# Seven block products in place of eight in the second ffn's first product, and one unrolled block for the whole program

### Which function is being tuned?

```python
x = np.ascontiguousarray(attn_out.transpose(0, 2, 1, 3)).reshape(B * S, H * D)   # 2304 x 512
h = x @ w_in                                        # 512 x 2048
x = (np.maximum(h, 0.0) + alpha * np.minimum(h, 0.0)) @ w_out      # 2048 x 512
h = x @ w2_in
g = np.where(h > 0.0, h, np.exp(np.minimum(h, 0.0)) - 1.0)
return g @ w2_out
```

### What was edited?

The 2304 tokens of the second ffn go in 3 pairs of tiles. With j over 8 pairs of chunks (chunk j and chunk j + 8), the four blocks h of 2 tiles by 2 chunks are computed together by Winograd's form of Strassen's scheme: seven block products (2 x 3 matmuls of 384 columns each) of sums of weight blocks and sums of token blocks, in place of eight. The sums of weights are made once by GpSimd, split into high and low parts, written to DRAM (`scratch`) during the first ffn's tiles 3 and 4 and read back, 256 KB for each block product, through a ring of 12 buffers, 168 times in all. The sums of token blocks are made by GpSimd for each pair of tiles. The seven products take turns on two PSUM banks (6 and 7), ScalarE copies the first, and VectorE adds the others up with that copy into the four blocks of h in SBUF. Then come min, exp, the joined last step and the split, per block. The second products of the four blocks of one j run behind the block products of the next. All loops over the tiles are unrolled into the one block, and the second block is gone (its removed code is not shown in full below).

```diff
+            NPR, HC, HK = 7, FC // 2, KC // 2
+            TILE_PAIRS = TILES // 2
+            LAST_J = TILE_PAIRS * HC
+            WOP = 2 * HK * P
+            RING = 12
+            UNITS_J = 4
+            TOK_HALF, FF_HALF = (0, 1, 1, 0), (0, 0, 1, 1)
+            t_sums = keep("t_sums", [P, 3, TG, HK, XW])
+            with ExitStack() as summing:
+                raw = keep("raw", [P, 2, 2, KC, P], F32, summing)
+                w_sums = keep("w_sums", [P, 5, HK, P], F32, summing)
+                parts = keep("parts", [P, NPR, 2, HK * P], F32R, summing)
+            ring = keep("ring", [P, RING, 2, HK, P], F32R)
+            w2_stage = keep("w2_stage", [P, 2, DM])
+            scratch = nc.dram_tensor("w2_in_parts", (HC, NPR, P, WOP), F32, kind="Internal").ap()
...
+            def x_block(t, p):
+
+                if p in (0, 1):
+                    return xT[:, 2 * t * TG:(2 * t + 1) * TG, HK * p:HK * (p + 1), :]
+                if p in (3, 4):
+                    k = HK * (p - 3)
+                    return xT[:, (2 * t + 1) * TG:(2 * t + 2) * TG, k:k + HK, :]
+                return t_sums[:, {2: 0, 5: 1, 6: 2}[p], :, :, :]
...
+            def split_block_hi(act, t, p):
+                if p in T_COUNT:
+                    act.wait_ge(t_done, 4 * t + T_COUNT[p])
+                if t:
+                    act.wait_ge(p_done, NPR * (HC * t - 1) + p + 1)
+                else:
+                    act.wait_ge(g1_done, (TILES - 1) * FC + (XOP * (p % X_OF + 1) + DM - 1) // DM)
+                act.activation(x_op(p)[:, 0, :, :].rearrange("p k (g q) -> p k g q", g=TG),
+                               x_block(t, p).rearrange("p g k q -> p k g q"), ACT.Copy).then_inc(xop_hi_done, 1)
+
+            def split_block_lo(dve, t, p):
+                dve.wait_ge(xop_hi_done, NPR * t + (p if t else FIRST_POSITION[p]) + 1)
+                dve.tensor_tensor(x_op(p)[:, 1, :, :].rearrange("p k (g q) -> p k g q", g=TG),
+                                  x_block(t, p).rearrange("p g k q -> p k g q"),
+                                  x_op(p)[:, 0, :, :].bitcast(F32).rearrange("p k (g q) -> p k g q", g=TG),
+                                  ALU.subtract).then_inc(xop_split, 1)
...
+            def bank_p(J, p):
+                return ps[:, 6 + (J + p) % 2, 0:TOK]
+
+            def product(pe, J, p):
+                t, s = J // HC, NPR * J + p
+                if J == 0 and p < 2:
+                    pe.wait_ge(g_done, (TILES - 1) * FC + FC - 1 + p)
+                elif p == 2:
+                    pe.wait_ge(copy_done, J + 1)
+                else:
+                    pe.wait_ge(add_done, NAD * J + p - 2 + (p < 2))
+                if J % HC == 0:
+                    pe.wait_ge(xop_split, NPR * t + (p if t else FIRST_POSITION[p]) + 1)
+                pe.wait_ge(ring_loaded[s % RING], 16 * (s // RING + 1))
+                for k in range(HK):
+                    last = three(pe, bank_p(J, p), (ring[:, s % RING, 0, k, :], ring[:, s % RING, 1, k, :]),
+                                 (x_op(p)[:, 0, k, :], x_op(p)[:, 1, k, :]), k == 0, k == HK - 1)
+                last.then_inc(p_done, 1)
...
+            def unit_product(pe, n, s):
+                J, i = n // UNITS_J, n % UNITS_J
+                t, j = J // HC, J % HC
+                chunk, bank = HC * FF_HALF[i] + j, TS * TOK_HALF[i] + s
+                if s == 0:
+                    pe.wait_ge(u_split, n + 1)
+                    pe.wait_ge(w2_split, chunk + 1)
+                if j == 0 and i < 2:
+                    if t:
+                        pe.wait_ge(out_copied, 2 * TS * (t - 1) + (bank + TS) % (2 * TS) + 1)
+                    elif bank < KC:
+                        pe.wait_ge(y_copied, (TILES - 1) * KC + bank + 1)
+                b, toks = n % NG, slice(s * P, (s + 1) * P)
+                last = three(pe, ps[:, bank, 0:DM], (common[:, b, 0, toks], common[:, b, 1, toks]),
+                             (w_hi[:, 1, chunk, :], w_out_lo[:, chunk, :]), j == 0 and i < 2, j == HC - 1 and i >= 2)
+                if s == TS - 1:
+                    last.then_inc(u2_done, 1)
+                elif j == HC - 1 and i >= 2:
+                    last.then_inc(out_done, 1)
...
+            def copy_h(act, J):
+                act.wait_ge(p_done, NPR * J + 1)
+                act.activation(h_parts[:, 0, :], bank_p(J, 0), ACT.Copy).then_inc(copy_done, 1)
+
+
+            SUMS = ["C11", "U", "V", "C12", "C22", "W", "C21"]
+            NAD = len(SUMS)
+            P0, U, V, W = (h_parts[:, n, :] for n in range(4))
+            C11, C12, C22, C21 = (h_units[:, n, :] for n in range(UNITS_J))
+            TERMS = {"C11": (1, P0, C11), "U": (2, P0, U), "V": (3, U, V), "C12": (4, V, C12), "C22": (5, V, C22),
+                     "W": (5, U, W), "C21": (6, W, C21)}
...
+            def min_h(dve, n):
+                J, i = n // UNITS_J, n % UNITS_J
+                dve.wait_ge(add_done, NAD * J + SUMS.index(UNIT_NAMES[i]) + 1)
+                if n >= 2:
+                    dve.wait_ge(elu_done, n - 1)
+                dve.tensor_scalar(lows[:, n % 2, :], h_units[:, i, :], 0.0, None, ALU.min).then_inc(min_done, 1)
+
+            def exp_h(act, n):
+                act.wait_ge(min_done, n + 1)
+                act.activation(lows[:, n % 2, :], lows[:, n % 2, :], ACT.Exp).then_inc(exp_done, 1)
+
+            def elu_h(dve, n):
+                dve.wait_ge(exp_done, n + 1)
+                dve.scalar_tensor_tensor(out=h_units[:, n % UNITS_J, :], in0=lows[:, n % 2, :], scalar=-1.0,
+                                         in1=h_units[:, n % UNITS_J, :], op0=ALU.add, op1=ALU.max).then_inc(elu_done, 1)
+
+            def unit_hi(act, n):
+                act.wait_ge(elu_done, n + 1)
+                if n >= NG:
+                    act.wait_ge(u2_done, n + 1 - NG)
+                act.activation(common[:, n % NG, 0, :], h_units[:, n % UNITS_J, :], ACT.Copy).then_inc(u_hi_done, 1)
+
+            def unit_lo(dve, n):
+                dve.wait_ge(u_hi_done, n + 1)
+                dve.tensor_tensor(common[:, n % NG, 1, :], h_units[:, n % UNITS_J, :],
+                                  common[:, n % NG, 0, :].bitcast(F32), ALU.subtract).then_inc(u_split, 1)
...
+            BEHIND = [1, 2, 1, 2, 2, 2, 2]
+            COPIES_BEHIND = {5: [0, 1], 6: [2, 3]}
+
+            SPLITS_BEHIND = {1: 0, 2: 1, 3: 2, 4: 3}
+            LATE_SPLITS = {0: 4, 1: 5, 2: 6}
+
+            def splits_behind(J, p):
+
+                if J % HC == HC - 1 and J + 1 < LAST_J and p in SPLITS_BEHIND:
+                    return [(J // HC + 1, SPLITS_BEHIND[p])]
+                if J and J % HC == 0 and p in LATE_SPLITS:
+                    return [(J // HC, LATE_SPLITS[p])]
+                return []
...
+                def load_parts(s):
+                    if s >= RING:
+                        sp.wait_ge(p_done, s - RING + 1)
+                    sp.dma_start(ring[:, s % RING, :, :, :].bitcast(F32).rearrange("p w k f -> p (w k f)"),
+                                 scratch[s // NPR % HC, s % NPR, :, :]).then_inc(ring_loaded[s % RING], 16)
...
+                for J in range(LAST_J):
+                    behind = 0
+                    for p in range(NPR):
+                        product(pe, J, p)
+                        for n in range(behind, behind + BEHIND[p]):
+                            if J == 0:
+                                second_product(pe, TILES - 1, *LAST_SECONDS[n])
+                            else:
+                                unit_product(pe, UNITS_J * (J - 1) + n // TS, n % TS)
+                        behind += BEHIND[p]
+                for n in range(UNITS_J * TS):
+                    unit_product(pe, UNITS_J * (LAST_J - 1) + n // TS, n % TS)
...
+                for J in range(LAST_J):
+                    n = UNITS_J * J
+                    for p in range(NPR):
+                        if p == 0 and J:
+                            elu_h(dve, n - 1)
+                            unit_lo(dve, n - 2)
+                        elif p == 1:
+                            if J:
+                                unit_lo(dve, n - 1)
+                            add_h(dve, J, "C11")
+                            min_h(dve, n)
+                        elif p == 2:
+                            elu_h(dve, n)
+                            add_h(dve, J, "U")
+                        elif p == 3:
+                            unit_lo(dve, n)
+                            if J == 0:
+                                g_lo_part(dve, TILES - 1, FC - 1)
+                            add_h(dve, J, "V")
+                        elif p == 4:
+                            add_h(dve, J, "C12")
+                            min_h(dve, n + 1)
+                        elif p == 5:
+                            elu_h(dve, n + 1)
+                            add_h(dve, J, "C22")
+                            min_h(dve, n + 2)
+                            add_h(dve, J, "W")
```

(223 more changed lines are left out.)

339 lines of the change are left out of this document (233 added, 106 removed).

### Where does the old version spend its time?

How to read it: one execution, slowest core, us unless ns; L and a number is a source line. 1 busy time by engine, 2 the same in 40 slices (tenths; PEclk the granted TensorE clock), 3 DMA queues, 4 the chain that set the end, 5 groups by cost and what they waited for, 6 DMA issues and landing times.

```text
span 974.5 us, 15347 instructions
## 1 busy us (share of the span) xinstructions
PE 960.0 (99%) x5759; PEld 909.4 (93%) x5764; DVE 489.6 (50%) x940; ACT 302.8 (31%) x719; POOL 204.2 (21%) x235
## 2 busy tenths in 40 slices
PE   8999999999999999999999999999999999999998
PEld 6999999999999989999999989899899999998997
DVE  6876556555565535444454464443444443434432
ACT  6853233333333221121121132232322322323322
POOL 3899922222220300000018840000000000000000
PEclk9999999999999999999999999999999999999999
DMA  7755521222210101000004410000000000000000
GB/s 171 163 153 138 149 51 40 51 51 52 51 29 23 28 14 44 1 0 0 0 0 129 129 44 1 1 32 0 32 0 0 32 0 0 32 0 0 32 0 32
DMA packets 88188, 41.56 MB, mean 43 GB/s; under 512 B 63056, under 2 KB 79440, under 8 KB 88144
## 3 DMA queue, kind: packets, MB, share of 16 engines
q1 hardware_dynamic: 86960, 40.69, 15.7%
q10 hardware_dynamic: 1184, 0.30, 0.2%
HBM read 36.25 MB, written 4.72 MB: 42 GB/s over the span
## 4 chain that ended last, share of the span: by engine, by line
PE 61%; DVE 1%; issue 0%; ACT 0%; ACTq 0%; DVEq 0%
PE ps L227 20%; PE ps L226 20%; PE ps L225 20%; DVE x_lo_rest L294 0%; ACT x_hi_rest L290 0%; DVE act_g_rest L301 0%; ACT stage L1003 0%; DVE act_g_rest L304 0%; ACTq L290 0%; DVEq L1058 0%; DVEq L294 0%; ACT g_hi_rest L312 0%; ACTq L322 0%; DVEq L1050 0%; ACTq L1002 0%
## 5 line engine op out<-in xcount | busy, mean ns | idle before, releaser
L225 PE MATMUL ps<-x_hi_rest,w_lo 128*128 128x384 f32 x576 | 194.4, 337 | 4.4 <-DVE x_lo_rest L294 4.4
L227 PE MATMUL ps<-x_hi_rest,w_hi 128*128 128x384 f32 x576 | 194.6, 338 | 0.0
L226 PE MATMUL ps<-x_lo_rest,w_hi 128*128 128x384 f32 x576 | 194.1, 337 | 0.0
L312 ACT ACTIVATE g_hi_rest<-act_g_rest 128x384 fp32r<-128x384 f32 x144 | 75.7, 526 | 220.0 <-DVE act_g_rest L304 159.6
L316 DVE TENSOR_TENSOR g_lo_rest<-act_g_rest,g_hi_rest 128x384 fp32r<-128x384 f32 x144 | 81.3, 564 | 86.5 <-ACT g_hi_rest L312 86.5
L994 ACT ACTIVATE act_g_rest<-low 128x384 f32<-128x384 f32 x96 | 50.5, 526 | 216.2 <-DVE low L1033 216.2
L225 PEld LDWEIGHTS ps<-x_hi_rest,w_lo 128*128 128x128 f32 x576 | 108.9, 189 | 8.9 <-DVE x_lo_rest L294 5.3
L227 PE MATMUL ps<-w_hi,g_hi_rest 128*128 128x512 f32 x288 | 114.2, 397 | 0.0
L226 PE MATMUL ps<-w_lo,g_hi_rest 128*128 128x512 f32 x288 | 114.2, 397 | 0.0
L225 PE MATMUL ps<-w_hi,g_lo_rest 128*128 128x512 f32 x288 | 113.4, 394 | 0.0
L226 PEld LDWEIGHTS ps<-x_lo_rest,w_hi 128*128 128x128 f32 x576 | 108.8, 189 | 3.9
(11 more groups left out here) (90 smaller groups left out, 1645.1 us busy)
## 6 DMA issues: line engine op xcount, KB each, us to landing
qk_nat<-in_q SPq DMA_DIRECT2D x32, 144.0 KB, 2.9
v_nat<-in_v SPq DMA_DIRECT2D x16, 288.0 KB
out<-stage SPq DMA_DIRECT2D x18, 256.0 KB, 2.0
qk_nat<-in_k SPq DMA_DIRECT2D x30, 144.0 KB, 3.3
v_blk<-in_v SPq DMA_DIRECT2D x64, 67.5 KB
xT<-in_moe_w_in SPq DMA_DIRECT2D x16, 256.0 KB, 3.0
xT<-in_moe_w_out SPq DMA_DIRECT2D x16, 256.0 KB, 3.7
stage<-in_moe_w_in SPq DMA_DIRECT2D x16, 256.0 KB, 2.8
```

The costliest lines, as they stand in the source:

```text
L225: pe.matmul(psum, l_lo, r_hi, start=start, stop=False)
L226: pe.matmul(psum, l_hi, r_lo, start=False, stop=False)
L227: return pe.matmul(psum, l_hi, r_hi, start=False, stop=stop)
L312: act.activation(buf.g_hi[:, c % buf.ng, :], buf.act_g[:, c % 2, :], ACT.Copy).then_inc(g_hi_done, 1)
```

### How long did it take before?

| | before |
|---|---|
| time, median of 3 (lowest to highest) | 975.15 us (974.59 to 976.37) |
| the profiled execution | 976.26 us, span 974.5 us |
| TensorE matmuls (PE) | 960.0 us busy, 99%, 5759 |
| VectorE (DVE) | 489.6 us busy, 50% |
| ScalarE (ACT) | 302.8 us busy, 31% |
| GpSimd (POOL) | 204.2 us busy, 21% |
| second ffn, ScalarE exp and high part, 128x384 | 526 ns each |
| DMA in the first slices of 24 us | 138 to 171 GB/s |
| mean granted TensorE clock | 0.998 |

### What did the forecast say?

TensorE, busy 99% of the span, was taken to bound the second ffn. The sum was 975 - 25 (matmuls) - 6 (block boundaries) + 8 (changes of pair) = 952, put at 951 us since VectorE may do better at the changes; range 942 to 962.

### What happened to the run time?

New time over old: 0.9932, so faster.

| | before | after |
|---|---|---|
| time, median of 9 (lowest to highest) | 976.36 us (974.47 to 977.76) | 968.57 us (967.21 to 971.77) |
| profiled execution: span | 974.5 us | 967.1 us |
| TensorE busy, matmuls | 960.0 us, 5759 | 940.8 us, 5620 |
| VectorE busy | 489.6 us | 576.2 us |
| GpSimd busy | 204.2 us | 272.2 us |

The ratio is 0.9932, 95% interval 0.9915 to 0.9948: faster by some 7.8 us, where 24 were forecast, and outside the range of 942 to 962.

The account below looks back on a forecast made before the run.

Parts of the forecast that it names:

- ordinary steps 15.82 us in place of 15.68: Second ffn: a step lasts 15.7 us on TensorE, VectorE needs 10.6 us of it, and an ordinary step should not stall.
- The step that failed: GpSimd's sums fit beside the first ffn; no time was added for them.
- The matmuls removed: Second ffn: 2 x 3 matmuls fewer in each of 24 steps, 144 of 384 columns at 0.173 us, 25 us less.
- The gain of 6 us from joining the blocks: Block boundaries at 345 to 440 and 565 to 570 us: TensorE's idle 2.3 and 2.4 us and 1.4 us of lowered clock go.
- The changes of pair: Two changes of the pair of tiles, second ffn: 4 us of waits at each, 8 us added with the clock.
- VectorE is nearly full: At the changes of pair, seven double-width splits join on ScalarE and VectorE; VectorE reaches 14 us of a step's 15.7.
- The rival: Only two banks: 168 block products each wait 0.4 us for VectorE, 67 us, ending at 1011 us; slower by over 0.2%: 0.05.

### Why was the prediction wrong?

**The main cause.** The change took away 25 us of matmuls and gave back 20.8 us in new waits of TensorE, most of them for VectorE, and 12.7 us of these were made by GpSimd. GpSimd forms the sums of token blocks in three runs of four subtractions of 2 us each. While such a subtraction runs, a VectorE operation with all its operands in SBUF takes up to 2.1 us in place of 0.56, and TensorE waits for it, or for an output copy of ScalarE's that stands behind it. With the subtractions cut to 4 elements a partition, and none of VectorE's work changed, the kernel took 955.1 us in place of 968.6. With all of that work kept but spread out, and VectorE's low parts of the next pair's tokens issued one block product later, it took 949.9 us, ratio 0.9717 to the kernel before.

The sum, from the starts of the matmuls in the traces before and after. A step is the work of one j in the second ffn; there are 24, counted from 0, and an ordinary one lasts 15.82 us:

| term | forecast | measured |
|---|---|---|
| 144 matmuls of 384 columns, by their number (2550 and 2406 after 300 us) and distance | -25 | -25.0 |
| waits in the kernel before, at 361 to 366 and at 566 to 573 us | -6 | -1.7 and -4.3 |
| changes of pair of tiles, by themselves | +8 | +7.0 |
| GpSimd's sums: before the first ffn's last tile | 0 | +5.8 |
| GpSimd's sums: step 1 | 0 | +2.0 |
| GpSimd's sums: steps 8 and 9 | 0 | +4.9 |
| ordinary steps 15.82 us in place of 15.68 | 0 | +3.2 |
| step 1, a bank not yet copied by ScalarE | 0 | +1.1 |
| sum | -23 | -7.0; spans 974.5 to 967.1, -7.4 |

Not in the sum: by 358 us the profiled run after is 1.2 us ahead at the same place of the program, and its end, from the last matmul's start, is 0.5 us longer. That leaves 0.3 us unexplained.

**The step that failed** is the one that put GpSimd's sums at no cost, since they fit beside the first ffn; they cost 12.7 us. It asked only whether GpSimd had room; it did not ask what GpSimd does to VectorE while it works. For the sums of weights it held: from 370 to 490 us GpSimd was busy 56.6 us of 120, and TensorE all 120. For the sums of token blocks it did not, and only the first run of these lies beside the first ffn. The second starts at 578 us, in step 1, and the third at 702 us, late in step 8, and runs into step 9, since GpSimd starts them as soon as their inputs are ready. These three runs cost 12.7 us by the starts of the matmuls and 13.5 us by the time of the kernel without them. That the length of the single GpSimd instruction counts, and not GpSimd's time in all, was shown by cutting each into four: the same work, at the same places, took 959.2 us, though GpSimd was busy for longer.

**The matmuls removed** were sized rightly. As many put back, by doing the first block product of each step twice, cost 23.4 us in the kernel of 949.9 us, 1.06 us in each ordinary step. In the changed kernel they cost only 18.9, because five steps are as long as the other engines make them, with or without six more matmuls.

**The gain of 6 us from joining the blocks** came true in size (6.0 us), but 4.3 us of it had another cause than the boundary. That is luck: before, GpSimd was splitting the second ffn's weights at 562 to 570 us, and VectorE's four low parts of x took 7.97 us beside it. Unrolling the loops of the kernel before changed nothing (976.8 beside 977.0 us); cutting five of GpSimd's subtractions short won 4.5 us. The changed kernel removed this collision and put a dearer one a tile earlier. The rest, 1.7 us, comes from the other place, where the two blocks met: the wait of 1.99 us there is gone after the change, and it stayed while only the loops were unrolled, but another just before it grew from 0.33 to 0.79 us. Joining the blocks was not tried alone.

**The changes of pair** were forecast at 4 us each and cost 3.5 where GpSimd is idle (steps 15 to 17: 0.1, 2.35 and 1.06 us over the ordinary step). So that term was sized about rightly, but not by the cause that was named, that VectorE is nearly full: in these steps it stood still up to 1.33 us, waiting in its order for a high part of ScalarE's. With its low parts of the next pair's tokens issued one block product later, and no work less, steps 8 and 16 fell to 15.82 us and the kernel to 961.5.

**The rival** of the prediction, that each of the 168 block products waits 0.4 us for its bank, did not happen: the ordinary steps show no waits. They are 0.14 us longer than the matmul distances give, since most of the block products' matmuls stand 0.177 us apart, not 0.173. Loading the ring of weight parts only once (968.1 us) did not change that; its cause stays open. With 3.2 us it is a second term that the prediction had at nothing.

### What carries over to other kernels?

When work is moved to an idle GpSimd, ask which VectorE operations with all operands in SBUF run at the same moment and how much slack they have; count each as lasting about as long as the GpSimd instruction that it meets (2.1 us beside 2.0, 0.95 beside 0.9). Keep GpSimd's instructions short, put one at a time into VectorE's pauses with a wait, and don't let it start as soon as its inputs are ready. A VectorE operation that takes several times its usual length in a timeline, at an average load of 60%, is the sign to look for.

### What did the runs show of the hardware that was not expected?

- Four VectorE low parts of 128x384 took 8.50 us beside four GpSimd subtractions of 128x768, 3.58 us beside the same work in pieces of 128x192, and 1.95 us alone. The addition with one operand in PSUM took 0.55 us in every case. GpSimd lost less in each instruction, but lost too: 2.0 us in place of 1.84 for a whole one, up to 0.92 in place of 0.6 for a piece.
- The two engines met in the kernel before as well, for 4.3 us of TensorE's time: there VectorE's four low parts took 1.3, 2.8, 1.4 and 2.8 us beside GpSimd instructions of 1.1 to 1.4 and 2.6 us.
- After three waits of 1 to 1.3 us in a row TensorE ran at the lower of its clock levels for some 3 us (matmuls of 384 columns 0.32 us apart from 502.5 us on, granted clock 0.67 from 500 to 505 us), which made these waits dearer by 1.5 us. It did so again after the wait of 3.3 us in step 9 (granted clock 0.57 from 713 to 717 us).
